# A fused causal filter and two feed-forward layers: layer two's ELU as a negated relu, an exponential and one VectorE pass, its low-part sums on GpSimd, a lag of four units, plain low parts in the first two stages, and the filter's taps on new dates

## The chip, the cores and the metric

The kernel runs on one core of one Trainium2 chip. The metric is the device time of one launch in microseconds (us). The core's engines run side by side, each from its own queue in order: TensorE (PE, matrix products, with PEld for its weight loads), VectorE (DVE), ScalarE (ACT), GpSimd (POOL) and SyncE (SP, which here only issues DMAs). Semaphores order them.

## What is computed

`x` has 2 sequences of 4096 tokens with 192 channels. A causal filter of 7 taps runs along the tokens, with softmax weights for each of 8 groups of channels. Then come two feed-forward layers of width 2048, the first with SiLU and the second with ELU.

```python
w = softmax(weight, axis=-1)                          # 8 heads x 7 taps
x = filter(x, w).reshape(8192, 192)
h = x @ moe_w_in;   x = (h * sigmoid(h)) @ moe_w_out  # layer one
h = x @ moe2_w_in
g = np.where(h > 0, h, exp(minimum(h, 0)) - 1)        # layer two
return g @ moe2_w_out
```

## The kernel before

**Tiles and stages.** The 8192 tokens are 16 chunks of 512. A stage is one chunk through one layer; a group of 4 chunks goes through layer one (4 stages) and then through layer two (4 stages), so there are 32 stages: 0 to 3 layer one, 4 to 7 layer two, 8 to 11 layer one, and so on. A stage has 8 units, each 256 of the 2048 hidden columns as two halves of 128; there are 256 units, numbered u through the whole kernel.

**High and low parts.** Each fp32 factor is split into a part rounded to fp32r ("hi") and the remainder ("lo"); a product is made of hi by hi, hi by lo and lo by hi. The 192 channels are 128 and 64. All steady matmuls use 64 of the array's rows (`LOW` is partitions 0 to 63, `HIGH` 64 to 127), so one of each half runs at the same time.

**TensorE.** `first` (L873) makes a unit's hidden values in `hid`, two PSUM buffers used in turn: 9 matmuls for each half of the rows. `second` (L904) adds a unit's share of the output to three banks of `ring` (x, y, z): 9 matmuls for each half, of which the last of bank z uses `gsum`, the sum of the two halves of the low parts, with blocks of `w_out` that GpSimd made as differences (L375, L377, L379). `high_rows` and `low_rows` are two streams; they are issued alternately, HIGH 7 instructions ahead (`LEAD`). Period u of a stream is `second(v)` and then `first(u)`, with v = u - 3 up to unit 31 and u - 4 from then on (`second_of`). The queue is one and in order: a wait at any matmul stops both streams.

**From a unit's hidden values to its gates.** In layer one ACT computes SiLU of `hid` twice, to `g` (L522) and, rounded, to `ghi` (L490); DVE makes `glo` = g - ghi (L680) and `gsum` (L687). In layer two ACT computes exp to a gate buffer (L522; `g` or `stg`), DVE takes min(e, 1) - 1 (L693) and max(h, 0) + e (L696), ACT rounds that to `ghi` one unit later (L459), and DVE makes `glo` and `gsum`. `hid` of unit u is needed free for `first(u + 2)`; it is free when ACT has read it twice (layer one) or when L696 has read it (layer two). `ghi` and `glo` have three buffers (`NG`), `gsum` two.

**Emptying the banks.** When a stage's last `second` is done, ACT copies bank x to `main` (L431, L432), DVE adds bank y and a half of `main` into `tail` (L728 in layer one, L731 in layer two), ACT copies the rest of bank y to `main` (L436), which waits for that sum as the same rows of `main` are used, and DVE adds bank z (L742). The next stage's banks x, y, z are a free one, the old x and the old y. Layer one's results become layer two's input four stages later (L440, L447, L747, L753).

**The filter and the weights.** The filter of a chunk is 14 taps on DVE (7 of 512 columns to `mixa`, L595 and L583, and 7 of 256 to `mixb`), then ACT rounds (L410, L416) and DVE takes the low parts (`conv_low_a` L600, `conv_low_b` L607). A chunk with c % 4 not 0 does this in the stage before its own; each of the others has four stages for it. Weights come in 16 pieces, 8 for each layer; DVE makes their low parts (L615, L622, L628).

**The order of work** is written out by hand: each engine runs a loop over u, and lists (`tap_period`, `hi_a_period`, `SPLIT2`, `out_period`, `evac_period`, ...) say at which u a step is issued. SP's DMAs are sorted by the same dates.

## Time and profile before

| | us |
|---|---|
| median of 3 runs | 1103.42 (1102.8 to 1119.27) |
| the profiled execution | 1102.82 |
| its span in the trace | 1101.1 |

The profile is one execution, taken by the hardware. Busy times are sums over an engine's instructions; matmuls are pipelined and overlap, so a busy PE is not a PE at its peak. Behind a row of the trace, "[a <-X]" says that the engine idled a us before it and that X ended the wait. A row of the windows gives a stretch, its length, the busy us (x instructions) of PE, PEld, DVE, ACT and POOL, the granted clock as a share of full speed, the DMA share and GB/s.

### The profile page before, as it was taken

The page shows a single profiled execution, that of the slowest core. Times are in us where ns is not written, and L with a number is a line of the kernel's source. Part 1 is how long each engine was busy: PE and PEld are TensorE (multiplying, and loading weights), DVE is VectorE, ACT ScalarE, POOL GpSimd, SP SyncE. Part 2 cuts the span into 40 slices and gives each one's busy share as a digit, 9 for nine tenths or more (in the row PEclk, how much of TensorE's full clock was granted, in tenths as well). Part 3 has the DMA queues.
Part 4 walks back from the last instruction along what each step waited for, and adds up shares of the span by engine and source line. Part 5 has one row for each costly group of instructions (what it writes and reads, how often), then busy time and mean ns, then how long its engine had stood idle before and what let it go on. Part 6 is the DMA issues. An engine that isn't in the chain of part 4 may idle for free. (4 is left out here: it accounts for less than half of the span.)

```text
span 1101.1 us, 22309 instructions
## 1 busy us (share of the span) xinstructions
PE 1042.3 (95%) x9219; PEld 931.4 (85%) x9219; DVE 950.9 (86%) x1205; ACT 673.7 (61%) x808; POOL 29.1 (3%) x55
## 2 busy tenths in 40 slices
PE   8698899999999999999999999999999999999998
PEld 6587788788899999878889999978778999989887
DVE  8776689999988766999997886799999787689998
ACT  6555586555576666655566776655556667665554
POOL 3300020000000000000000000000000000000000
PEclk9899899999999999999999999999999999999999
DMA  6201110000110000000001000000010000000000
GB/s 182 71 8 32 32 35 1 15 2 15 30 30 1 16 16 1 1 16 15 21 10 30 16 13 4 2 1 15 16 30 15 16 1 1 1 1 16 15 6 25
DMA packets 19957, 21.47 MB, mean 20 GB/s; under 512 B 4496, under 2 KB 14736, under 8 KB 19856
## 3 DMA queue, kind: packets, MB, share of 16 engines
q1 hardware_dynamic: 19552, 19.64, 6.6%
q8 instruction: 74, 1.21, 0.5%
q10 hardware_dynamic: 304, 0.40, 0.1%
q14 instruction: 27, 0.22, 0.1%
HBM read 13.74 MB, written 6.29 MB: 18 GB/s over the span
## 5 line engine op out<-in xcount | busy, mean ns | idle before, releaser
L873 PE MATMUL hid<-xs,wi 64*128 64x512 f32 x4335 | 877.6, 380 | 42.1 <-DVE xs L607 25.8
L904 PE MATMUL ring<-ghi,wo 64*128 64x512 f32 x3054 | 774.9, 383 | 11.1 <-ACT main L436 7.1
L873 PEld LDWEIGHTS hid<-xs,wi 64*128 64x128 f32 x4335 | 692.2, 187 | 104.3 <-issue 46.4
L904 PEld LDWEIGHTS ring<-ghi,wo 64*128 64x128 f32 x3054 | 475.1, 187 | 43.1 <-ACT main L436 17.0
L904 PE MATMUL ring<-glo,wo 64*128 64x512 f32 x1018 | 384.9, 378 | 0.5 <-DVE glo L669 0.4
L522 ACT ACTIVATE g<-hid 128x1024 f32<-128x1024 f32 x213 | 217.7, 1022 | 191.6 <-PE hid L873 190.9
L680 DVE TENSOR_TENSOR glo<-g,ghi 128x1024 fp32r<-128x1024 f32 x214 | 261.7, 1223 | 49.1 <-ACT ghi L490 26.7
L687 DVE TENSOR_TENSOR gsum<-glo 128x512 fp32r<-128x512 f32 x255 | 176.4, 692 | 57.9 <-PE ring L904 53.4
L904 PEld LDWEIGHTS ring<-glo,wo 64*128 64x128 f32 x1018 | 190.3, 187 | 8.8 <-DVE glo L669 0.8
L490 ACT ACTIVATE ghi<-hid 128x1024 fp32r<-128x1024 f32 x125 | 127.4, 1019 | 109.8 <-PE ring L904 60.2
L904 PE MATMUL ring<-gsum,wo 64*128 64x512 f32 x509 | 192.6, 378 | 0.2 <-DVE gsum L687 0.2
L696 DVE SCALAR_TENSOR_TENSOR g<-hid,g 128x1024 f32<-128x1024 f32 x87 | 106.6, 1225 | 3.0
L904 PEld LDWEIGHTS ring<-gsum,wo 64*128 64x128 f32 x509 | 95.5, 188 | 5.0 <-DVE gsum L687 1.0
L459 ACT ACTIVATE ghi<-g 128x1024 fp32r<-128x1024 f32 x87 | 91.4, 1051 | 10.8 <-DVE g L696 10.1
L873 PE MATMUL hid<-xd,wi 64*128 64x512 f32 x255 | 96.6, 379 | 0.0
L522 ACT ACTIVATE stg<-hid 128x1024 f32<-128x1024 f32 x40 | 41.0, 1024 | 69.1 <-PE hid L873 69.0
L583 DVE SCALAR_TENSOR_TENSOR mixa<-xa,tap,mixa 128x512 f32<-128x512 f32 x95 | 71.2, 749 | 1.8
L693 DVE TENSOR_SCALAR g<-g 128x1024 f32<-128x1024 f32 x87 | 59.9, 688 | 0.7 <-ACT g L522 0.4
L696 DVE SCALAR_TENSOR_TENSOR stg<-hid,stg 128x1024 f32<-128x1024 f32 x40 | 49.0, 1225 | 1.4
L873 PEld LDWEIGHTS hid<-xd,wi 64*128 64x128 f32 x255 | 47.9, 188 | 1.8
L680 DVE TENSOR_TENSOR glo<-stg,ghi 128x1024 fp32r<-128x1024 f32 x40 | 48.6, 1216 | 0.0
L583 DVE SCALAR_TENSOR_TENSOR mixb<-xb,tap,mixb 128x256 f32<-128x256 f32 x90 | 43.5, 483 | 2.0
(76 smaller groups left out, 458.1 us busy)
## 6 DMA issues: line engine op xcount, KB each, us to landing
stg<-w_in SPq DMA_DIRECT2D x16, 256.0 KB, 3.2
outT<-main SPq DMA_DIRECT2D x16, 256.0 KB, 2.0
xa<-x_rows SPq DMA_DIRECT2D x15, 259.0 KB, 3.2
outT<-tail SPq DMA_DIRECT2D x16, 128.0 KB, 2.3
xb<-x_rows SPq DMA_DIRECT2D x30, 65.5 KB, 2.9
stg<-w_out SPq DMA_DIRECT2D x16, 96.0 KB, 2.3
stg<-w_out SPq DMA_DIRECT2D x16, 64.0 KB, 2.2
stg<-w_out SPq DMA_DIRECT2D x16, 32.0 KB, 2.4
```

The source lines that it names most:

```text
L459: eng.activation(ghi[:, u % NG, :], gate(u), ACT.Copy).then_inc(s_ghi2, 1)
L490: eng.activation(ghi[:, u % NG, :], hidden(u), ACT.Silu).then_inc(s_ghi1, 1)
L522: eng.activation(gate(u), hidden(u), fn).then_inc(s_fn, 1)
L583: eng.scalar_tensor_tensor(m, src, w, m, ALU.mult, ALU.add).then_inc(done, 1)
L680: eng.tensor_tensor(glo[:, u % NG, :], gate(u), ghi[:, u % NG, :].bitcast(F32), ALU.subtract).then_inc(s_glo, 1)
L687: eng.tensor_tensor(gsum[:, u % 2, :], glo[:, u % NG, 0:TOK].bitcast(F32), glo[:, u % NG, TOK:2 * TOK].bitcast(F32), ALU.add).then_inc(s_g ...
L693: eng.tensor_scalar(e, e, 1.0, -1.0, ALU.min, ALU.add).then_inc(s_em1, 1)
L696: eng.scalar_tensor_tensor(e, hid[u % 2][:, :], 0.0, e, ALU.max, ALU.add).then_inc(s_elu, 1)
L873: return eng.matmul(hidden_part(u, t), wt, in_turn(mv), start=start, stop=stop)
L904: return eng.matmul(to, wo[layer(s)][rows, j, k:k + P], in_turn(mv), start=rows != LOW and j == 0 and n == 0, stop=stop)
```

## The change

Layer two: ACT now makes relu(-h) into the gate buffer and then exp(-that) in place, and DVE makes max(e - 1, h) in one instruction; `gsum` of layer two is made by GpSimd. Layer one: ACT makes SiLU once and rounds it by a copy from the gate buffer, at the end of its list (`round_gate`); `hid` is free after the one SiLU; DVE makes `glo` and `gsum` at the end of its list. Units 0 to 15 and unit 255 use no `gsum`: `second` has there two plain low matmuls each in banks x and y and two in bank z, 10 for each half in place of 9. `second` lags by 4 units from the start. Bank x is copied to `tail`'s upper rows and `main` by ACT in layer one and by DVE in layer two, and the copy of bank y no longer waits for the sum. DVE makes a third of the differences of `w_out`, GpSimd the rest in four pairs of 128x256. ACT takes the first taps of both groups for most chunks; taps, conversions, weight pieces have new dates, and the third gate buffer lies in other slots of `stg`.

```diff
-    SHORT = 3
-    LONGER = GROUP * NPAIR
+    LAG = 4
+    OPENED = 3
+    PLAIN = 2 * NPAIR
...
-    def second_of(u):
-        if u == LONGER:
-            return None
-        return u - SHORT if u < LONGER else u - SHORT - 1
-
     def evac_period(s, k):
-        return NPAIR * (s + 1) - 1 + (SHORT - 1 if s < GROUP - 1 else SHORT) + k
+        return NPAIR * (s + 1) + LAG - 2 + k
...
         if c == 1:
-            return [2, 2, 3, 3, 3, 4, 4, 4, 5, 5, 5, 5, 5, 6][i]
+            return [1, 1, 2, 2, 3, 3, 3, 3, 4, 4, 4, 5, 5, 5][i]
         if c % GROUP == 0:
             return NPAIR * (stage_of(c, 0) - GROUP + i // 4) + (0, 1, 6, 7)[i % 4]
-        return NPAIR * (stage_of(c, 0) - 1) + [0, 0, 0, 1, 1, 1, 2, 3, 3, 4, 4, 4, 5, 5][i]
+        return NPAIR * (stage_of(c, 0) - 1) + [-2, -1, -1, 0, 0, 1, 1, 3, 4, 4, 4, 5, 5, 5][i]
...
         if c == 1:
-            return 5
-        return NPAIR * stage_of(c, 0) - (17 if c % GROUP == 0 else 5)
+            return 4
+        return NPAIR * stage_of(c, 0) - (17 if c % GROUP == 0 else 6)
...
         if c == 1:
-            return 6
+            return 4
...
         if c == 1:
-            return 7
-        return NPAIR * stage_of(c, 0) - (3 if c % GROUP == 0 else 1)
...
+            return 6
+        return NPAIR * stage_of(c, 0) - (3 if c % GROUP == 0 else 2)
...
+    def by_scalar(c, grp):
+        return c == 1 and grp == 1 or c % GROUP != 0 and c > 1
+
+    SPLIT2 = [9, 11, 13, 14, 22, 30, 32, 34]
...
-        return max(q - 1, 1) if q < 7 else 7
+        return SPLIT2[q - NPAIR] if q >= NPAIR else q + 1
+
+
+    def summed(v):
+        return PLAIN <= v < NUNIT - 1
+
+    def sums_before(v, l):
+        return sum(1 for i in range(v) if summed(i) and layer(i // NPAIR) == l)
...
-        gsum = sb("gsum", [P, 2, TOK], F32R)
+        gsum = sb("gsum", [P, NG, TOK], F32R)
...
-        spare = stg[:, :, :].rearrange("p q n -> p (q n)")[:, STG:STG + 2 * TOK]
+        spare = stg[:, :, :].rearrange("p q n -> p (q n)")[:, 0:2 * TOK]
...
+            def differences(l, half):
+                eng.wait_ge(s_woh, 2 * (l * NPAIR + 4 * half + 4))
+                for at, of, less in ((8, 0, 11), (13, 7, 10)):
+                    to, first, other = [wo[l][:, 4 * half:4 * half + 4, i * REST:(i + 1) * REST]
+                                        for i in (at, of, less)]
+                    eng.tensor_tensor(to, first.bitcast(F32), other.bitcast(F32), ALU.subtract).then_inc(s_wod, 1)
+
+            def gate_sum(u):
+                eng.wait_ge(s_glo, u + 1)
+                eng.wait_ge(s_mm2, u - NG + 1)
+                eng.tensor_tensor(gsum[:, u % NG, :], glo[:, u % NG, 0:TOK].bitcast(F32),
+                                  glo[:, u % NG, TOK:2 * TOK].bitcast(F32), ALU.add).then_inc(s_gsum[1], 1)
+
+            for l, half in ((0, 0), (0, 1), (1, 0)):
+                differences(l, half)
+            for u in range(NUNIT):
+                if layer(u // NPAIR) and summed(u):
+                    gate_sum(u)
+                if u == GROUP * NPAIR + 2:
+                    differences(1, 1)
...
+            def first_tap(c, grp):
...
+                    eng.wait_ge(s_chia, c)
+                    eng.wait_ge(s_xlo, 3 * c - 2)
+                    eng.activation(mixa[:, :], xa[:, c % 2, 0:TOK], ACT.Copy, scale=tap[:, 0, 0:1])\
+                       .then_inc(s_tapa, 1)
+
...
-                eng.activation(main[HIGH, :], bank_x(s)[LOW, :], ACT.Copy).then_inc(s_fromx, 1)
-                eng.activation(main[LOW, :], bank_x(s)[HIGH, :], ACT.Copy).then_inc(s_fromx, 1)
+
+
+            def from_x(s):
+                main_free(s)
+                eng.wait_ge(s_tail, s)
+                eng.wait_ge(s_x, NPAIR * (s + 1))
+                eng.activation(tail[HIGH, :], bank_x(s)[LOW, :], ACT.Copy).then_inc(s_fromx[0], 1)
+                eng.activation(main[LOW, :], bank_x(s)[HIGH, :], ACT.Copy).then_inc(s_fromx[0], 1)
 
             def from_y(s):
-                eng.wait_ge(s_tail, s + 1)
+                main_free(s)
+                eng.wait_ge(s_y, NPAIR * (s + 1))
                 eng.activation(main[HIGH, :], bank_y(s)[LOW, :], ACT.Copy).then_inc(s_fromy, 1)
...
-                    fn = ACT.Exp if layer(u // NPAIR) else ACT.Silu
...
+                        eng.activation(g[:, 0, TOK:2 * TOK], hidden_part(0, 1), ACT.Silu).then_inc(s_fn, 1)
+                    elif layer(u // NPAIR) == 0:
+                        eng.activation(gate(u), hidden(u), ACT.Silu).then_inc(s_fn, 1)
...
                     else:
-                        eng.activation(gate(u), hidden(u), fn).then_inc(s_fn, 1)
-                    if u == 1:
-                        eng.wait_ge(s_fn, 2)
-                        eng.activation(ghi[:, 1, :], g[:, 1, :], ACT.Copy).then_inc(s_ghi1, 1)
-                    if u >= LONGER:
-                        take_x(u)
+                        eng.activation(gate(u), hidden(u), ACT.Relu, scale=-1.0).then_inc(s_relu, 1)
+                        eng.wait_ge(s_relu, urank(u))
+                        eng.activation(gate(u), gate(u), ACT.Exp, scale=-1.0).then_inc(s_fn, 1)
+                    empty(u)
                     if after_next(u):
                         gate_hi(u - 1)
-                    for s in range(NSTAGE - 1):
-                        if evac_period(s, 0) == u:
-                            from_y(s)
 
...
-                if LONGER <= u < NUNIT and layer(u // NPAIR) == 0:
-                    silu_hi(u)
-
-            from_x(NSTAGE - 1)
+                if 0 < u < NUNIT and layer(u // NPAIR) == 0:
+                    round_gate(u)
...
+                eng.wait_ge(s_woh, 2 * q + 2)
+                eng.tensor_tensor(two(wo_at(q, 3, 2), 1), two(stg_out(q, 2, 2), 1),
+                                  two(wo_at(q, 0, 8), 7).bitcast(F32), ALU.subtract).then_inc(s_wol, 1)
...
-                if u >= 2:
-                    eng.wait_ge(s_mm2, u - 1)
-                eng.tensor_tensor(gsum[:, u % 2, :], glo[:, u % NG, 0:TOK].bitcast(F32),
-                                  glo[:, u % NG, TOK:2 * TOK].bitcast(F32), ALU.add).then_inc(s_gsum, 1)
+                eng.wait_ge(s_mm2, u - NG + 1)
+                eng.tensor_tensor(gsum[:, u % NG, :], glo[:, u % NG, 0:TOK].bitcast(F32),
+                                  glo[:, u % NG, TOK:2 * TOK].bitcast(F32), ALU.add).then_inc(s_gsum[0], 1)
...
             def elu(u):
                 e = gate(u)
                 eng.wait_ge(s_fn, u + 1)
-                eng.tensor_scalar(e, e, 1.0, -1.0, ALU.min, ALU.add).then_inc(s_em1, 1)
-                take_tail(u)
-                eng.wait_ge(s_em1, urank(u))
-                eng.scalar_tensor_tensor(e, hid[u % 2][:, :], 0.0, e, ALU.max, ALU.add).then_inc(s_elu, 1)
+                eng.scalar_tensor_tensor(e, e, -1.0, hid[u % 2][:, :], ALU.add, ALU.max).then_inc(s_elu, 1)
...
+                    eng.wait_ge(s_store, 32 * second_layer_before(s))
+
+            def tail_free(s):
                 if s:
                     eng.wait_ge(s_x2hi, 2 * first_layer_before(s))
                     eng.wait_ge(s_x2lo, 2 * first_layer_before(s))
                 if second_layer_before(s):
                     eng.wait_ge(s_store, 32 * second_layer_before(s))
...
+                main_free(s)
...
+                tail_free(s)
+                eng.wait_ge(s_y, NPAIR * (s + 1))
+                eng.wait_ge(s_fromx[layer(s)], from_x_before(s) + 1)
...
-                    eng.tensor_tensor(as_made(tail[HIGH, :]), by_sixteen(bank_y(s)[HIGH, :]),
-                                      by_sixteen(main[HIGH, :]), ALU.add).then_inc(s_tail, 1)
+                    eng.tensor_tensor(as_made(tail[LOW, :]), by_sixteen(bank_y(s)[HIGH, :]),
+                                      by_sixteen(tail[HIGH, :]), ALU.add).then_inc(s_tail, 1)
                 else:
-                    eng.tensor_tensor(tail[HIGH, :], bank_y(s)[HIGH, :], main[HIGH, :], ALU.add).then_inc(s_tail, 1)
+                    eng.tensor_tensor(tail[LOW, :], bank_y(s)[HIGH, :], tail[HIGH, :], ALU.add).then_inc(s_tail, 1)
 
             def take_tail(u):
                 for s in range(NSTAGE - 1):
                     if evac_period(s, 0) == u:
+                        if layer(s):
+                            from_x(s)
                         sum_tail(s)
...
-                if 0 < u < NUNIT and not after_next(u) and (u < LONGER or layer(u // NPAIR)):
-                    gate_sum(u - 1)
+                if u < NUNIT:
+                    take_tail(u)
...
+                elif u < NUNIT and layer(u // NPAIR):
+                    elu(u)
+                    if after_next(u):
+                        gate_low(u - 1)
+                elif u == 0:
...
-                if LONGER <= u < NUNIT and layer(u // NPAIR) == 0:
-                    gate_sum(u - 1)
+                if 0 < u < NUNIT and layer(u // NPAIR) == 0:
                     gate_low(u)
+                    if summed(u):
+                        gate_sum(u)
+            from_x(NSTAGE - 1)
...
                         eng.wait_ge(s_fn, u - 1)
-                        if u > 2:
-                            eng.wait_ge(s_ghi1, urank(u - 2) - 1)
...
-                    eng.wait_ge(s_fromx, 2 * s)
+                    eng.wait_ge(s_fromx[layer(s - 1)], from_x_before(s - 1) + 2)
 
             def z_free(s):
                 if s:
                     eng.wait_ge(s_fromy, s)
+                    eng.wait_ge(s_tail, s)
...
+            def second_banks(v):
+                if summed(v):
+                    return [[(9, "hi", 0), (6, "hi", 1), (12, "lo", 1)], [(0, "hi", 0), (11, "hi", 1), (8, "lo", 0)],
+                            [(2, "hi", 0), (4, "hi", 1), (10, "sum", 0)]]
+                return [[(9, "hi", 0), (6, "hi", 1), (9, "lo", 0), (6, "lo", 1)],
+                        [(0, "hi", 0), (11, "hi", 1), (0, "lo", 0), (11, "lo", 1)], [(2, "hi", 0), (4, "hi", 1)]]
+
             def second(v, rows, bank, n, stop=False):
                 s, j = divmod(v, NPAIR)
...
```

## Rows read from the trace of the kernel before

**Rows 1.** The page's first part: busy us, share of the span, instructions.
```profile
PE 1042.3 (95%) x9219; PEld 931.4 (85%) x9219; DVE 950.9 (86%) x1205; ACT 673.7 (61%) x808; POOL 29.1 (3%) x55
```
**Rows 2.** Timeline of PE alone, mid-run: start, us, instruction; one unit apart.
```profile
600.09 0.38 PE L904 MATMUL ring<-ghi,wo 64*128 64x512 f32 x1
...
603.98 0.38 PE L904 MATMUL ring<-ghi,wo 64*128 64x512 f32 x1
```
**Rows 3.** Windows: stages 0 to 3, stage 0 alone, stages 4-7, 12-15, 16-19.
```profile
15.70:163.70 148.00, 125.71 (x1048) 106.72 (x1046) 112.81 (x171) 91.53 (x134) 24.42 (x40) 0.92 0.18 49
15.70:45.00 29.30, 24.01 (x190) 18.96 (x188) 26.40 (x46) 17.92 (x31) 13.04 (x19) 0.94 0.43 121
163.70:297.20 133.50, 127.85 (x1142) 108.74 (x1140) 130.88 (x158) 77.15 (x88) 2.77 (x6) 1.00 0.04 13
429.10:562.90 133.80, 129.18 (x1156) 108.75 (x1155) 127.86 (x150) 76.03 (x84) 0.00 (x0) 1.00 0.05 13
562.90:694.80 131.90, 126.97 (x1155) 122.91 (x1153) 103.46 (x136) 87.58 (x102) 0.00 (x0) 1.00 0.05 13
```
**Rows 4.** Groups by line and shape, DVE, whole run.
```profile
L680 DVE TENSOR_TENSOR glo<-g,ghi 128x1024 fp32r<-128x1024 f32 x214 | 261.7, 1223 | 49.1 <-ACT ghi L490 26.7 <-ACT g L522 18.3 <-issue 3.6
L687 DVE TENSOR_TENSOR gsum<-glo 128x512 fp32r<-128x512 f32 x255 | 176.4, 692 | 57.9 <-PE ring L904 53.4
L696 DVE SCALAR_TENSOR_TENSOR g<-hid,g 128x1024 f32<-128x1024 f32 x87 | 106.6, 1225 | 3.0
L583 DVE SCALAR_TENSOR_TENSOR mixa<-xa,tap,mixa 128x512 f32<-128x512 f32 x95 | 71.2, 749 | 1.8
L693 DVE TENSOR_SCALAR g<-g 128x1024 f32<-128x1024 f32 x87 | 59.9, 688 | 0.7 <-ACT g L522 0.4
L731 DVE TENSOR_TENSOR tail<-ring,main 64x512 f32<-64x512 f32 x16 | 11.1, 695 | 1.0 <-PE ring L904 0.5
L628 DVE TENSOR_TENSOR wo<-stg,wo 128x256 fp32r<-128x256 f32 x16 | 8.1, 512 | 0.4 <-ACT wo L399 0.4
```
**Rows 5.** Timeline of DVE alone in stage 13, a stage of layer two.
```profile
480.23 1.23 DVE L696 SCALAR_TENSOR_TENSOR g<-hid,g 128x1024 f32<-128x1024 f32 x1
...
486.94 0.69 DVE L687 TENSOR_TENSOR gsum<-glo 128x512 fp32r<-128x512 f32 x1
...
490.67 0.69 DVE L687 TENSOR_TENSOR gsum<-glo 128x512 fp32r<-128x512 f32 x1
```
**Rows 6.** Timeline of ACT alone in the same stage.
```profile
475.60 1.02 ACT L522 ACTIVATE g<-hid 128x1024 f32<-128x1024 f32 x1 [2.42 <-PE hid L873]
476.64 0.59 ACT L431 ACTIVATE main<-ring 64x512 f32<-64x512 f32 x1
...
485.10 1.02 ACT L522 ACTIVATE g<-hid 128x1024 f32<-128x1024 f32 x1 [2.27 <-PE hid L873]
```
**Rows 7.** Groups by line and shape, ACT, whole run.
```profile
L459 ACT ACTIVATE ghi<-g 128x1024 fp32r<-128x1024 f32 x87 | 91.4, 1051 | 10.8 <-DVE g L696 10.1
...
L522 ACT ACT_TABLE_LOAD x7 | 9.0, 1283 | 0.4
```
**Rows 8.** Timeline of POOL alone, start of the kernel.
```profile
14.52 0.32 POOL L375 TENSOR_TENSOR wo<-stg,wo 128x64 fp32r<-128x64 f32 x1 [13.12 <-ACT wo L400]
...
15.27 0.64 POOL L379 TENSOR_TENSOR wo<-stg,wo 128x128 fp32r<-128x128 f32 x1
...
19.11 1.30 POOL L377 TENSOR_TENSOR wo<-stg,wo 128x64 fp32r<-128x64 f32 x1
```
**Rows 9.** Timeline of DVE alone in stage 0.
```profile
18.88 1.34 DVE L680 TENSOR_TENSOR glo<-g,ghi 128x1024 fp32r<-128x1024 f32 x1
...
53.75 0.56 DVE L607 SCALAR_TENSOR_TENSOR xs<-mixb,tstat,xs 64x256 fp32r<-64x256 f32 x1
```
**Rows 10.** Waits, whole run: who waited for whom, us in total, times, longest.
```profile
DVE glo L680 <- ACT ghi L490: 26.7, 41, 2.8
PE hid L873 <- DVE xs L607: 25.8, 12, 5.3
```

More of the change, by code:

```diff
@@ new lines, in high_rows @@
+                        for b, bank in enumerate(second_banks(v)):
+                            for n, (_, part, _) in enumerate(bank):
+                                if n == 0 and j == 0:
+                                    free[b](s)
+                                elif n == 0:
+                                    eng.wait_ge([s_x, s_y, s_mm2][b], v)
+                                if b == 0 and n == 2:
+                                    low_ready(v)
+                                    if summed(v):
+                                        differences_ready(v)
+                                if part == "sum":
+                                    sum_ready(v)
+                                last = second(v, HIGH, b, n)
+                                if n == len(bank) - 1:
+                                    last.then_inc([s_highx, s_highy, s_highz][b], 1)
+                                yield
@@ L1047, in second_whole @@
             def second_whole(v):
[L1048 removed]
+                end = v == NUNIT - 1
                 if end:
```

250 lines of the change are left out of this document (89 added, 161 removed).

## The prediction

> **What bounds the kernel now.** The page's first part comes first [rows 1]: PE is busy 95% of the span, DVE 86%, ACT 61% and GpSimd 3%. That does not say yet whether PE waits. The timeline of PE gives the measure: the same matmul returns after 603.98 - 600.09 = 3.89 us [rows 2], and a unit has 36 matmuls, so undisturbed PE needs 0.108 us for each (two run side by side). With that, each window's count of matmuls gives its loss [rows 3]. Stages 0 to 3: 148.0 - 1048 x 0.108 = 34.8 us. Stages 4 to 7: 133.5 - 123.3 = 10.2. Stages 12 to 15 (stages 20 to 23 repeat them): 133.8 - 124.8 = 9.0. Stages 16 to 19 (three such groups): 131.9 - 124.7 = 7.2. Together 34.8 + 10.2 + 18.0 + 21.6 = 84.6 us in which PE waited or ran at a lowered clock; the rest is PE's own work, the start and the end.
>
> What it waits for differs. In layer two DVE is the limit: 127.86 us busy of 133.8 [rows 3], and one unit of exp - 1, max, low part and sum takes 490.67 - 486.94 = 3.73 us there [rows 5] against PE's 3.89, so each tap (0.75 us, [rows 4]) or emptied bank puts DVE behind. In layer one the starts of the stages wait for the filter's low parts: PE waited 25.8 us in 12 waits for L607 [rows 10]. In stages 0 to 3 both come together, DVE is busy 26.40 of stage 0's 29.30 us, and the granted clock averages 0.92 where the later groups have 1.00 [rows 3].
>
> **The change in layer two.** DVE loses L693 (0.69) and `gsum` (0.69) and keeps one pass of L696's size (1.225) and `glo` (1.22) [rows 4]: 2.4 us a unit in place of 3.73. A stage adds two copies out of a bank, which have no row; bounds are 0.5 (L628, 256 columns) and 0.7 (L731, out of the same bank) [rows 4], and I take 0.65. With the two sums of the banks (0.7 each) and 4 taps, a stage is 8 x 2.4 + 1.3 + 1.4 + 3.0 = 24.9 us of PE's 31.1: DVE is no longer the limit.
>
> ACT gains a pass. Relu and exp have no rows of their own in this form; SiLU and exp out of PSUM take 1.02 [rows 6] and a copy out of SBUF 1.05 [rows 7], so a unit has 1.02 + 1.05 + 1.05 = 3.1 us of 3.89. It fits, but the path through `hid` grows longer, and this is what is late next: from the start of relu to the end of DVE's pass it is 1.02 + 1.05 + 1.23 and two hand-overs. ACT behind its own result starts 0.02 us later (475.60 + 1.02, then 476.64, [rows 6]); I take 0.05 for each, 3.4 in all. What PE tolerates can be read in stage 13: DVE's pass ended at 480.23 + 1.23 = 481.46 [rows 5], and ACT, which had waited 2.27 us for PE, started the unit two later at 485.10 [rows 6], 3.64 us on. Two units take 7.78, so up to 7.78 - 3.64 = 4.1 us cost nothing. 3.4 fits with 0.7 to spare. Where a stage's banks are emptied DVE starts its pass about 0.5 later, which still fits.
>
> It doesn't fit where layer one passes to layer two. The first exp loads a table (1.283 us, [rows 7]), 0.6 over; two units later ACT has 1.2 + 0.6 us of bank copies between exp and the rounding, then the next input's rounding, and is late by about 1.5 over the next two. I take 2.0 us for each such passage, and 4.6 for the first, where the last two weight pieces fall in the same units. With 0.4 for each other stage: stages 4 to 7 take 124.4 + 4.6 = 129.0 (32 x 3.89 = 124.4), against 133.5: -4.5. Stages 12 to 15 and 20 to 23 take 124.4 + 2.0 + 1.2 = 127.6, against 133.8: -6.2 each. The last layer-two group has no taps to lose; I give it -0.5.
>
> **GpSimd's sums.** Their price is not in the trace: 512 columns contiguous. From below, 128x64 took 0.32 [rows 8], and from there to 128 columns in 0.64 is 5 ns a column at most: 512 columns would be 2.6. A third of that slope cannot be excluded: 1.1. I take 1.6, between them and nearer the lower, as the 128-column row writes two separate blocks. The sum is wanted at the ninth slot of `second`, four units on. Counted from the start of a unit's period: its hidden values are done at 5.8 (25 pairs of matmuls of 0.216, and 0.38 for the last, [rows 2]); the rounding and `glo` follow the next unit's pass, 3.89 + 3.4 + 1.2 later, at 14.3; the sum is wanted at 4 x 3.89 + 8 x 0.216 = 17.3. So nearly 3 us hide it: 1.6 costs nothing, 2.6 nearly nothing, and a tap that goes ahead of it (0.75) would make 2.6 late by 0.6, a quarter of it in each unit, as the loop through `second` spans four.
>
> The two engines do hold each other up: GpSimd's 64 columns at 19.11 took 1.30 in place of 0.32 [rows 8], while DVE's low part ran from 18.88 to 20.22 in 1.34 in place of 1.22 [rows 4, 9]. The Trainium skill says why (SBUF — State Buffer, "Who interferes with whom"): a DVE instruction with two SBUF inputs and a GpSimd instruction that reads SBUF hold one shared port pair exclusively, and whoever starts first blocks the other. By that rule the sums could stop DVE's next `glo` for 1.6 us a unit, which speaks against the change. By the rows the sum starts just behind `glo`, and the next instruction of that kind is due 2.6 us later, so it blocks at most a tap.
>
> **The change in layer one.** ACT's second SiLU becomes a copy (1.05 for 1.02), nothing. `hid` is free one pass earlier; bank y's copy no longer waits for DVE's sum; the filter's taps start two units earlier, two of 14 go to ACT, and `conv_low_b` comes one unit earlier. ACT's fullest units (six copies of about 0.5, or both bank copies with a conversion) are 4.6 to 4.8 us, 0.9 over, and the next unit recovers that, as `hid` is already free. The DMAs of layer two's weights move with their dates from units 15 to 31 to units 9 to 34; SP has only loads of `x` and stores besides, each slot is refilled a unit or more ahead, so I cost them at nothing; if one came late, the first passage would lose its landing time. So the wait for L607 goes, and the one behind bank y. I leave 1.5 of 7.2 us in each of three groups: 131.9 - 125.9 = -6.0 each, -18 together.
>
> **Stages 0 to 3.** Work: 16 units with one more pair of matmuls, 16 x 0.216 = +3.5; one unit's `second` falls behind the window by the longer lag, -1.9; 113.2 + 1.6 = 114.8. DVE's queue sets when the first stage ends. Before, chunk 1's last filter part ended at 53.75 + 0.56 = 54.3 [rows 9]. Of that, eight sums go (8 x 0.69 = 5.5), five pairs of differences of `w_out` come from GpSimd (about 0.4 each, by L628's 0.51 for twice the columns [rows 4]: +2.0), `glo` of one unit and two of L628 go behind it (-2.2), and the waits of `glo` for ACT's second SiLU (26.7 us in 41 over the run, up to 2.8, [rows 10]) no longer stand before the taps: two of them here, about -5. That gives 54.3 - 10.7 = 43.6, when PE paced by itself would want it at about 42: PE waits 1.6 there, in place of 5.3 [rows 10], and about as long for each of three weight pieces before, which stand in the same queue. In stages 1 to 3 DVE's list is no longer than PE's 4.1 or 3.89 a unit. I give the waits and the clock 9 us: 124 in place of 148, -24.
>
> **The sum.** -24 - 4.5 - 12.4 - 18 - 0.5 = -59.4. The span becomes 1101.1 - 59.4 = 1041.7; the profiled execution took 1102.82, 1.7 more than its span, so 1043.4, and I say 1043. The median of the runs, 1103.42, is 0.6 above that execution.
>
> **Rivals.** *Late sums.* GpSimd needs 2.6 us or more, or is held up by DVE: late by 0.6, 0.15 a unit, 127 units, 19 us: 1062. For it speaks GpSimd's 1.30-us row [rows 8], against it the 3 us of cover. Chance 0.17.
>
> *The start stays.* DVE's list in stages 0 and 1 is still late at each stage's start, half of the 24 us remains: 1055. For it speaks DVE's 26.40 us of 29.30 [rows 3]. Chance 0.13.
>
> *The path through hid.* If the hand-overs are 0.5 rather than 0.05, the path is 4.3 to 4.6; what is over 4.1 is paid half in each unit, 0.25 x 127 = 32 us: 1075. Chance 0.08.
>
> *Slower: a table for relu.* If relu and exp lay in different tables, each unit of layer two would load twice: 3.1 + 2 x 1.283 = 5.7 us a unit on ACT [rows 7], 1.8 over PE's 3.89, so 127 x 1.8 = 230 us: 1273. It decides from 0.8 us of loads a unit on, so from the first. Against it: copies stand between exps and SiLUs all through the run, and there are only the 7 loads behind L522, one at each passage between the layers [rows 7]. The Trainium skill (ScalarE: Activation LUTs, "Table sets: the hidden batching unit") says that cheap functions such as relu are in every set; by that no load is added and the sum stands. No row here shows a relu. Chance 0.05.
>
> **How the numbers follow.** The forecast has 0.57 and its own range 1029 to 1057: below, all of layer one's and layer two's losses but the passages go; above, the first stages keep 10 more. Low stays at 1029; the upper end takes in late sums and the start, and most of the longer path: 1073. About 2% is what a measurement of this kernel can tell from no change, here 1081 to 1125. Faster by more than that are the forecast, late sums, the start, and most of the path: 0.88. Same: 0.06, a part of the path and of mixtures. Slower: 0.06, the table and a sum longer than 3.9 us, which would make GpSimd the limit.
>
> **What would show it.** Layer-two windows near 127 us with DVE under 105 busy; the sum's mean under 2.6 us on POOL; relu's line at 1.02 and no more table loads than before; no wait of `first` for L607 over 1 us outside stage 0; stages 0 to 3 in about 124. A GpSimd line with a mean over 2.6, or long waits of PE for `gsum` or for the new L696, would make it wrong.

## The result and the profile after

The changed kernel takes 1045.34 us (median of four runs, 1043.17 to 1046.07) against 1103.11 for the kernel before: a ratio of 0.9478 with a 95% interval of 0.9456 to 0.9499, so 58 us or 5.2% less. One of the four runs of the kernel before, 1119.27, was in a slower state and is left out of the ratio. The profiled execution's span is 1042.4 us.

The busy line of the changed kernel, the page's first part (engine, busy us, share of the span, instructions); it answers to [rows 1]:

```profile
PE 1022.5 (98%) x9252; PEld 949.7 (91%) x9252; DVE 804.6 (77%) x960; ACT 803.7 (77%) x925; POOL 193.7 (19%) x142
```

VectorE is no longer close to the bound; ScalarE and VectorE now carry the same, and GpSimd has a fifth of the span in work. By stages, as [rows 3], the windows of the changed kernel (stages 0 to 3, 4 to 7, 12 to 15, 16 to 19; columns: stretch, length, busy us of PE, PEld, DVE, ACT, POOL with counts, granted clock, DMA share, GB/s):

```profile
15.70:136.20 120.50, 117.43 (x1072) 113.85 (x1072) 102.91 (x165) 94.32 (x135) 6.35 (x6) 1.00 0.23 60
136.20:264.90 128.70, 126.24 (x1156) 113.92 (x1154) 98.11 (x107) 107.20 (x116) 45.09 (x31) 1.00 0.05 14
393.50:520.40 126.90, 125.91 (x1154) 109.47 (x1152) 94.21 (x97) 105.17 (x110) 42.62 (x29) 1.00 0.05 14
520.40:649.00 128.60, 126.54 (x1154) 125.28 (x1152) 103.00 (x127) 91.34 (x107) 4.72 (x3) 0.99 0.05 14
```

Set beside the terms of the prediction, with the windows that are not shown read in the same way:

| stretch | before | predicted | after |
|---|---|---|---|
| stages 0 to 3 | 148.0 | 124 | 120.5 |
| stages 4 to 7 | 133.5 | 129.0 | 128.7 |
| stages 12 to 15, 20 to 23 | 133.8 each | 127.6 each | 126.9, 127.0 |
| stages 8 to 11, 16 to 19, 24 to 27 | 131.9 each | 125.9 each | 128.6, 128.6, 126.9 |
| the last group and the end | 140.6 | 140.1 | 139.5 |

The differences from the prediction are -3.5, -0.3, -1.3, +6.4 and -0.6: together +0.7, which is the 1042.4 in place of 1041.7. The total owes its closeness to two misses of opposite sign. They show when one goes from groups to stages: of the four stages of a layer-one group, three now take the undisturbed 8 x 3.89 us, to within 0.1, and the first one loses 4.3, 4.3 and 2.6 us.

The groups of instructions of the changed kernel (engine, tile, shape, count; busy and mean ns; idle before them and what ended it):

```profile
L715 DVE SCALAR_TENSOR_TENSOR g<-g,hid 128x1024 f32<-128x1024 f32 x87 | 106.2, 1220 | 78.6 <-ACT g L549 78.2
L602 DVE SCALAR_TENSOR_TENSOR mixa<-xa,tap,mixa 128x512 f32<-128x512 f32 x95 | 76.8, 809 | 1.4
L549 ACT ACTIVATE g<-g 128x1024 f32<-128x1024 f32 x87 | 92.1, 1058 | 2.7
L547 ACT ACTIVATE g<-hid 128x1024 f32<-128x1024 f32 x87 | 89.2, 1025 | 50.9 <-PE hid L900 50.4
L549 ACT ACT_TABLE_LOAD x4 | 5.1, 1283 | 0.1
L387 POOL TENSOR_TENSOR gsum<-glo 128x512 fp32r<-128x512 f32 x127 | 184.3, 1451 | 774.5 <-DVE glo L702 774.5
```

The relu (L547) costs 1.025, the exponential behind it 1.058, VectorE's one pass (L715) 1.22. No table is loaded ahead of a relu: the four loads at L549 are those of the first exponential of each layer-two group. VectorE's idle time before its pass is new (78.2 us before L715, against 3.0 before L696 [rows 4]): it now waits for ScalarE, where before it was the one waited for. GpSimd's sum takes 1.45 us on average.

The path through `hid`, in stage 14, from the timelines of ScalarE and VectorE of the changed kernel (start, duration, line; in brackets the idle time before it):

```profile
465.89 1.02 ACT L547 ACTIVATE stg<-hid 128x1024 f32<-128x1024 f32 x1 [0.81 <-PE hid L900]
466.94 1.07 ACT L549 ACTIVATE stg<-stg 128x1024 f32<-128x1024 f32 x1
...
469.77 1.02 ACT L547 ACTIVATE g<-hid 128x1024 f32<-128x1024 f32 x1 [0.82 <-PE hid L900]
```

```profile
468.05 1.22 DVE L715 SCALAR_TENSOR_TENSOR stg<-stg,hid 128x1024 f32<-128x1024 f32 x1 [1.14 <-ACT stg L549]
...
472.27 0.69 DVE L763 TENSOR_TENSOR tail<-ring,tail 64x512 f32<-64x512 f32 x1
473.00 1.22 DVE L715 SCALAR_TENSOR_TENSOR g<-g,hid 128x1024 f32<-128x1024 f32 x1
```

From relu's start to the pass's end it is 469.27 - 465.89 = 3.38 us. In the next unit, with bank x's two copies and the sum into `tail` ahead of it on VectorE, the pass ends at 474.22; its relu began at 469.77, so 4.45, over the 4.1 that [rows 5, 6] gave as free. The second to fourth stage of each layer-two group that still has taps loses 0.2 to 0.5 us: in each of stages 6, 7, 14 and 15 one weight load of TensorE waits 0.4 us for such a pass (here at 474.27). Stages 29 and 30, which have no taps, lose nothing.

**The passage from layer two to layer one** is where the prediction saw nothing. VectorE's timeline at the start of stage 16 in the changed kernel:

```profile
525.28 2.43 DVE L602 SCALAR_TENSOR_TENSOR mixa<-xa,tap,mixa 128x512 f32<-128x512 f32 x2
...
528.77 2.43 DVE L602 SCALAR_TENSOR_TENSOR mixa<-xa,tap,mixa 128x512 f32<-128x512 f32 x2
...
532.98 1.53 DVE L602 SCALAR_TENSOR_TENSOR mixa<-xa,tap,mixa 128x512 f32<-128x512 f32 x2
...
535.68 0.69 DVE L708 TENSOR_TENSOR gsum<-glo 128x512 fp32r<-128x512 f32 x1
536.40 0.68 DVE L752 COPY tail<-ring 64x512 f32<-64x512 f32 x1
537.12 0.69 DVE L753 COPY main<-ring 64x512 f32<-64x512 f32 x1
```

GpSimd's timeline there, and TensorE's:

```profile
525.45 1.72 POOL L387 TENSOR_TENSOR gsum<-glo 128x512 fp32r<-128x512 f32 x1 [1.80 <-DVE glo L702]
```

```profile
537.86 0.48 PE L933 MATMUL ring<-ghi,wo 64*128 64x512 f32 x1 [2.06 <-DVE main L753]
```

VectorE has two taps (chunk 9's) in each of three units on end there, and in the first two of them one tap of the pair meets one of layer two's last GpSimd sums (525.45, 528.93) and is held: 2.43 us for two that take 1.53 without a sum. Behind these, and behind `glo` and `gsum` of layer one, VectorE comes to the two copies of bank x of stage 15 only at 536.40, and `second` for stage 16 wants that bank. TensorE stands 2.06 us. Then the clock falls: a window that begins 1.3 us behind the wait's end, and one at the same place of stage 24, where TensorE had waited 2.08 us:

```profile
539.20:542.60 3.40, 3.40 (x19) 3.14 (x16) 2.54 (x4) 1.16 (x3) 0.00 (x0) 0.51 0.38 116
794.60:798.00 3.40, 3.40 (x34) 3.40 (x32) 3.12 (x5) 2.31 (x3) 0.00 (x0) 1.00 0.39 118
```

At stage 16 the granted clock is 0.51 of full speed, the lower of its two levels (1.2 and 2.4 GHz), and 19 matmuls run where 34 run at stage 24. The stage with the wait alone loses 2.6 us (stage 24), those with wait and lowered clock 4.3 (stages 8 and 16).

### The profile page after: what moved, and what is told of

Its sections match the earlier page's. It is cut to its first block, busy times and chain, and to the rows that moved or that the text cites. A ratio compares the mean times of both kernels' runs of the same rounds, so it can differ in the third digit from the quotient of the medians.

```text
span 1042.4 us, 22418 instructions
## 1 busy us (share of the span) xinstructions
PE 1022.5 (98%) x9252; PEld 949.7 (91%) x9252; DVE 804.6 (77%) x960; ACT 803.7 (77%) x925; POOL 193.7 (19%) x142
## 4 chain that ended last, share of the span: by engine, by line
PE 84%; DVE 7%; issue 4%; ACT 3%; SPq 1%; DMA 1%; DVEq 0%; ACTq 0%
PE hid L900 42%; PE ring L933 42%; DVE glo L702 2%; DVE g L715 1%; DVE mixa L602 1%; ACT g L549 1%; ACT g L547 1%; DVE main L753 0%; DVE tail L752 0%; DMA stg<-w_in 0%; DVE wi L641 0%; DVE stg L715 0%; ACT stg L547 0%; SPq L334 0%; ACT tail L455 0%
## 5 line engine op out<-in xcount | busy, mean ns | idle before, releaser
L933 PEld LDWEIGHTS ring<-ghi,wo 64*128 64x128 f32 x3054 | 486.1, 186 | 30.5 <-DVE main L753 7.4
L933 PE MATMUL ring<-glo,wo 64*128 64x512 f32 x1084 | 396.4, 377 | 0.0
L387 POOL TENSOR_TENSOR gsum<-glo 128x512 fp32r<-128x512 f32 x127 | 184.3, 1451 | 774.5 <-DVE glo L702 774.5
L933 PEld LDWEIGHTS ring<-glo,wo 64*128 64x128 f32 x1084 | 201.6, 186 | 6.8 <-DVE glo L730 0.4
L542 ACT ACTIVATE g<-hid 128x1024 f32<-128x1024 f32 x126 | 128.7, 1022 | 76.9 <-PE hid L900 74.3
L933 PE MATMUL ring<-gsum,wo 64*128 64x512 f32 x476 | 179.7, 378 | 0.0
L516 ACT ACTIVATE ghi<-g 128x1024 fp32r<-128x1024 f32 x127 | 133.6, 1052 | 55.2 <-PE ring L933 54.4
L715 DVE SCALAR_TENSOR_TENSOR g<-g,hid 128x1024 f32<-128x1024 f32 x87 | 106.2, 1220 | 78.6 <-ACT g L549 78.2
L547 ACT ACTIVATE g<-hid 128x1024 f32<-128x1024 f32 x87 | 89.2, 1025 | 50.9 <-PE hid L900 50.4
L549 ACT ACTIVATE g<-g 128x1024 f32<-128x1024 f32 x87 | 92.1, 1058 | 2.7
L484 ACT ACTIVATE ghi<-g 128x1024 fp32r<-128x1024 f32 x87 | 91.2, 1049 | 1.6 <-DVE g L715 1.3
L715 DVE SCALAR_TENSOR_TENSOR stg<-stg,hid 128x1024 f32<-128x1024 f32 x40 | 48.8, 1220 | 41.6 <-ACT stg L549 41.3
L708 DVE TENSOR_TENSOR gsum<-glo 128x512 fp32r<-128x512 f32 x112 | 77.5, 692 | 3.8
L602 DVE SCALAR_TENSOR_TENSOR mixa<-xa,tap,mixa 128x512 f32<-128x512 f32 x95 | 76.8, 809 | 1.4
L547 ACT ACTIVATE stg<-hid 128x1024 f32<-128x1024 f32 x40 | 40.8, 1021 | 26.5 <-PE hid L900 26.2
```

The costliest lines, as they stand in the source:

```text
L387: eng.tensor_tensor(gsum[:, u % NG, :], glo[:, u % NG, 0:TOK].bitcast(F32), glo[:, u % NG, TOK:2 * TOK].bitcast(F32), ALU.add).then_inc(s_ ...
L484: eng.activation(ghi[:, u % NG, :], gate(u), ACT.Copy).then_inc(s_ghi2, 1)
L516: eng.activation(ghi[:, u % NG, :], gate(u), ACT.Copy).then_inc(s_ghi1, 1)
L542: eng.activation(gate(u), hidden(u), ACT.Silu).then_inc(s_fn, 1)
L547: eng.activation(gate(u), hidden(u), ACT.Relu, scale=-1.0).then_inc(s_relu, 1)
L549: eng.activation(gate(u), gate(u), ACT.Exp, scale=-1.0).then_inc(s_fn, 1)
```

## The experiments

All kernels below are the changed kernel with one edit, unless it is said otherwise, compared with the kernel before (about 1102.5 us). Stage losses are the length of a stage less 8 x 3.89 us.

**1. Layer two's sums back on VectorE.**

```diff
-                if layer(u // NPAIR) and summed(u):      # GpSimd's loop
-                    gate_sum(u)
...
                     gate_low(u - 1)                      # VectorE's loop, layer two
+                    gate_sum(u - 1)
```

(at both places where VectorE makes that low part, with the semaphore to match)

> The changed kernel with layer two's low-part sums back on VectorE (behind glo, as before); everything else as changed. Theory A (layer two lost time only because VectorE's list of 3.73 us a unit left no room): VectorE has 2.4 + 0.6 = 3.0 us a unit, 8 x 3.0 + 1.4 + 1.4 + 3.0 = 29.8 us a stage of PE's 31.1, so nearly all of the gain stays: 1042 to 1051 us, layer-two windows of four stages 127 to 129 us, and the taps of 512 columns are back at 0.75 us. Rival B (the banks and passages make VectorE late, and only both halves together give the room): about half of layer two's gain goes, 1055 to 1062.

Measured: 1050.63, ratio 0.9531 (0.9516 to 0.9545). The first theory's range held it. Stages of layer two that lost 0.2 to 0.5 lose 1.0 to 1.2. A group, and the taps of layer one's filter without a sum beside them (windows and lines of this kernel):

```profile
395.80:525.00 129.20, 127.31 (x1156) 109.28 (x1155) 113.39 (x126) 105.17 (x110) 0.00 (x0) 1.00 0.05 14
```

```profile
L594 DVE SCALAR_TENSOR_TENSOR mixa<-xa,tap,mixa 128x512 f32<-128x512 f32 x95 | 71.4, 752 | 1.4
```

VectorE is busy 113.39 of 129.20 us, still with room; the sums' move is worth about 5 us. The taps' mean falls from 809 to 752 ns, so GpSimd's sums do hold taps, by 95 x 0.057 = 5.4 us over the run. In the changed kernel's timeline that is six taps of 1.65 us, and all six stand at the passages from layer two to layer one, two at each, in the queue ahead of bank x's copies. Putting the sums back on VectorE does not cure the loss there: stages 8, 16 and 24 of this kernel still lose 3.9, 2.2 and 2.2 us, with waits of 1.8 for 2.06, as the sums themselves now stand in that queue.

**2. The ELU as before (exponential, two VectorE passes), the sums still on GpSimd.**

```diff
-                        eng.activation(gate(u), hidden(u), ACT.Relu, scale=-1.0).then_inc(s_relu, 1)
-                        eng.wait_ge(s_relu, urank(u))
-                        eng.activation(gate(u), gate(u), ACT.Exp, scale=-1.0).then_inc(s_fn, 1)
+                        eng.activation(gate(u), hidden(u), ACT.Exp).then_inc(s_fn, 1)
...
-                eng.scalar_tensor_tensor(e, e, -1.0, hid[u % 2][:, :], ALU.add, ALU.max).then_inc(s_elu, 1)
+                eng.tensor_scalar(e, e, 1.0, -1.0, ALU.min, ALU.add).then_inc(s_relu, 1)
+                eng.wait_ge(s_relu, urank(u))
+                eng.scalar_tensor_tensor(e, hid[u % 2][:, :], 0.0, e, ALU.max, ALU.add).then_inc(s_elu, 1)
```

> The changed kernel with the ELU of before (exp straight from hid on ScalarE, min and add, then max and add on VectorE); the sums stay on GpSimd. Theory A: VectorE again at 3.0 us a unit, ScalarE one pass of 1.06 shorter, path through hid 3.0 instead of 3.4: 1040 to 1049. Rival B (both halves needed): 1055 to 1062. Taps behind glo stay at 1.65 us, as GpSimd's sum starts first.

Measured: 1085.31, ratio 0.9843 (0.9828 to 0.9857). Both theories were far off.

**3. Both undone.** The edits of the last two kernels together.

> The changed kernel with both halves undone in layer two: ELU of before and sums on VectorE; lag, bank copies, layer one, start and dates as changed. Theory A: VectorE again at 3.73 us a unit plus taps and now two bank copies, 8 x 3.73 + 2.8 + 3.0 = 35.6 us a stage where it has taps: four-stage windows 136 to 142 us, 1075 to 1095 in all. Rival C (layer two gained by the lag and the bank order, not by VectorE's load): 1045 to 1055.

Measured: 1085.63, ratio 0.9853 (0.9836 to 0.987), as the first theory had it. The surprise lies beside it: with the old ELU it makes no difference that the runs can tell who does the sums (1085.31 and 1085.63). A layer-two group in kernel 2 and in kernel 3 (windows of each):

```profile
405.70:544.40 138.70, 130.22 (x1154) 107.63 (x1152) 131.35 (x127) 74.14 (x79) 44.40 (x29) 1.00 0.05 13
```

```profile
404.80:543.20 138.40, 130.31 (x1156) 109.61 (x1155) 132.25 (x156) 73.76 (x79) 0.00 (x0) 1.00 0.05 13
```

Kernel 2 has 29 instructions fewer on VectorE, and VectorE is as busy as in kernel 3. The group of the min-and-add pass, in kernel 2 and in kernel 3:

```profile
L713 DVE TENSOR_SCALAR g<-g 128x1024 f32<-128x1024 f32 x87 | 105.2, 1209 | 10.6 <-ACT g L547 9.9
```

```profile
L705 DVE TENSOR_SCALAR g<-g 128x1024 f32<-128x1024 f32 x87 | 59.8, 687 | 5.6 <-ACT g L539 5.3
```

It takes 0.687 us without sums on GpSimd and 1.209 on average with them. The timelines of VectorE and GpSimd in kernel 2 show how:

```profile
481.84 1.77 DVE L713 TENSOR_SCALAR g<-g 128x1024 f32<-128x1024 f32 x1
...
490.90 0.69 DVE L752 COPY tail<-ring 64x512 f32<-64x512 f32 x1
...
493.07 0.69 DVE L713 TENSOR_SCALAR g<-g 128x1024 f32<-128x1024 f32 x1
```

```profile
481.74 1.32 POOL L387 TENSOR_TENSOR gsum<-glo 128x512 fp32r<-128x512 f32 x1 [3.02 <-DVE glo L700]
...
490.56 1.45 POOL L387 TENSOR_TENSOR gsum<-glo 128x512 fp32r<-128x512 f32 x1 [3.02 <-DVE glo L700]
```

The pass that begins 0.1 us behind the sum's start ends 0.55 behind the sum's end: it stood still for most of the sum, and ran when that was done. The copy out of PSUM at 490.90 runs beside a sum in its usual 0.69, and so does the pass at 493.07, when no sum runs. So most of what VectorE saves by the sum's going (0.69) it pays back in the next unit's first pass (0.52 on average). The Trainium skill (SBUF — State Buffer, "Who interferes with whom") lists `tensor_scalar` among the operations that can take the shared port pair, and says that an instruction with at most one SBUF input outside the two-port modes does not contend. The rows agree with both: the one-input pass over SBUF stands, and the new ELU's pass, with one input in SBUF and one in PSUM, keeps its 1.22.

The four kernels make a square. Old ELU: 1085.6 with the sums on VectorE, 1085.3 on GpSimd. New ELU: 1050.6 and 1045.3. The ELU alone is worth 35 us, the sums alone 0.3, the sums behind the new ELU 5.3.

Kernel 3 also says why the undos add up to more than the 58 us: its layer-two groups take 138.4 where the kernel before took 133.8 [rows 3]. The changed kernel has given VectorE the copies of bank x in layer two, 8 instructions a group at 0.69, or 5.5 us, and with the old ELU VectorE, busy 132.25 of the 138.4, has no room for them. That is reckoned; no run gave ScalarE these copies back beside the old ELU.

**4. ScalarE copies bank x at the passages from layer two to layer one.**

```diff
+        def x_by_scalar(s):
+            return layer(s) == 0 or s % (2 * GROUP) == 2 * GROUP - 1 and s < NSTAGE - 1
...
-                        if layer(s) == 0:       # ScalarE's loop
+                        if x_by_scalar(s):
...
-                        if layer(s):            # VectorE's loop
+                        if not x_by_scalar(s):
```

> The changed kernel, but where layer two passes to layer one (stages 7, 15, 23) ScalarE and not VectorE copies bank x. The trace of the changed kernel has PE waiting 2.4 us there for VectorE's second copy, which stands behind glo, a sum and slowed taps, and about 2 us at a lowered clock behind two of the three. Theory A: all of that goes, 3 x 2.4 + 2 x 2 = 11 us, to 1034. Rival D (ScalarE, late there by a table load, only moves the wait to bank z or to the rounding): 1041 to 1045.

Measured: 1037.23, ratio 0.9407 (0.9393 to 0.9421). The waits for bank x's copies on VectorE are gone from the list, and stages 8, 16 and 24 lose 1.1 to 1.2 us in place of 4.3, 4.3 and 2.6. That shows the queue of VectorE to be the cause. The 8 us come from three places. Of the 1.1 that stay in each of these stages, 0.8 is again a wait for the same queue, now for VectorE's sum into `tail`, which stands behind the same `glo` and `gsum` (TensorE of this kernel; three such waits, 2.4 us together):

```profile
534.02 0.70 PE L936 MATMUL ring<-ghi,wo 64*128 64x512 f32 x4 [0.80 <-DVE tail L766]
```

**5. The filter on its old dates.**

```diff
-        return NPAIR * (stage_of(c, 0) - 1) + [-2, -1, -1, 0, 0, 1, 1, 3, 4, 4, 4, 5, 5, 5][i]
+        return NPAIR * (stage_of(c, 0) - 1) + [0, 0, 0, 1, 1, 1, 2, 3, 3, 4, 4, 4, 5, 5][i]
...
-        return NPAIR * stage_of(c, 0) - (17 if c % GROUP == 0 else 6)
+        return NPAIR * stage_of(c, 0) - (17 if c % GROUP == 0 else 5)
...
-        return NPAIR * stage_of(c, 0) - (3 if c % GROUP == 0 else 2)
+        return NPAIR * stage_of(c, 0) - (3 if c % GROUP == 0 else 1)
```

> The changed kernel with the filter's dates of before for the chunks that have one stage for it (taps from the start of the stage, conv_hi_a one unit later, conv_low_b one unit later). Theory A (layer one's stages lost their time to conv_low_b standing too late): PE waits for L626 again at 11 stage starts, 1.2 to 1.6 us each, and the last taps push the sums: 1045 + 11 x 1.4 = 1060, between 1055 and 1068. Rival E (the earlier freeing of hid and the bank copies took the loss away, the dates are slack): 1043 to 1048.

Measured: 1074.91, ratio 0.9748 (0.9732 to 0.9765), more than the first theory gave. The list of waits of this kernel:

```profile
PE hid L900 <- DVE xs L626: 23.3, 12, 3.0
```

Those are the 12 waits of [rows 10], one for each chunk with c % 4 not 0: the old dates bring back the old wait, nearly to the microsecond (25.8 before). The time is longer than the wait by what follows it. Stages 17 to 19 of this kernel, a window:

```profile
568.40:671.90 103.50, 97.43 (x868) 95.81 (x866) 73.84 (x93) 68.28 (x81) 0.00 (x0) 0.97 0.04 9
```

The clock averages 0.97 there, where the changed kernel's layer-one stages away from the passages have 1.00. Each of the nine stages 9 to 11, 17 to 19 and 25 to 27 loses 2.2 to 4.0 us, of which 1.9 (23.3 / 12, the mean) is the wait. How much of the rest is the clock was not separated.

**6. Plain low parts in the first stage alone.**

```diff
-    PLAIN = 2 * NPAIR
+    PLAIN = NPAIR
```

> The changed kernel with plain low parts in the first stage alone; the second stage uses sums again, on VectorE. PE has 8 x 0.216 = 1.7 us less to do, VectorE 8 x 0.6 = 4.8 us more in units 8 to 15. Theory A (VectorE sets the pace there): stages 0 to 3 become 2 to 5 us longer, 1047 to 1050. Rival F (PE's longer units set the pace in stage 1, VectorE has room): 1.7 us shorter, 1043 to 1044.

Measured: 1047.78, ratio 0.9508 (0.9494 to 0.9522). As expected; the start of this kernel, a window of stages 0 to 3:

```profile
15.70:140.60 124.90, 117.81 (x1056) 112.98 (x1054) 107.99 (x173) 94.50 (x135) 6.04 (x6) 0.99 0.22 58
```

It is 4.4 us longer with 16 matmuls fewer: in stage 1 the eight sums cost VectorE 8 x 0.69 = 5.5 us, and stage 2's start, which waits for VectorE's list, loses 5.0 in place of 1.8. The total grows by 2.4 only; in its profiled execution the passages lose 1.8 us less (2.6, 2.6 and 4.2).

**7. A lag of three.**

```diff
-    LAG = 4
+    LAG = 3
```

> The changed kernel with a lag of three units instead of four. By the prediction's dates a unit's low part of layer two is done 14.3 us after its period begins and would be wanted at 12.1, its sum is done at 15.7 and wanted at 13.4. Theory A (the lag is what hides ScalarE's longer path): PE is late by 2.2 to 2.3 us in each loop of three units, 0.75 a unit, 127 units, +95 us: 1120 to 1160, all of it in layer two. Rival G (the lag is spare): 1043 to 1055.

Measured: 1284.27, ratio 1.1658 (1.1636 to 1.168). The direction was right, the size far off. The timelines of ScalarE, VectorE and TensorE of this kernel over one unit:

```profile
594.53 1.02 ACT L547 ACTIVATE stg<-hid 128x1024 f32<-128x1024 f32 x1 [2.70 <-PE hid L900]
...
600.29 1.02 ACT L547 ACTIVATE g<-hid 128x1024 f32<-128x1024 f32 x1 [2.70 <-PE hid L900]
```

```profile
596.68 1.22 DVE L715 SCALAR_TENSOR_TENSOR stg<-stg,hid 128x1024 f32<-128x1024 f32 x1 [3.00 <-ACT stg L549]
597.82 1.22 DVE L702 TENSOR_TENSOR glo<-g,ghi 128x1024 fp32r<-128x1024 f32 x1
```

```profile
599.09 0.48 PE L933 MATMUL ring<-glo,wo 64*128 64x512 f32 x1 [0.75 <-DVE glo L702]
```

A layer-two unit takes 5.76 us; layer one keeps its 3.89. In layer two the rounding and the low part of a unit are issued behind the next unit's relu, exponential and pass, so they wait for the next unit's hidden values. From relu's start at 594.53 it is 4.51 us to the end of that low part (599.04), and the first matmul that reads it starts at 599.09 (TensorE's weight loads wait for `glo` 128 times in the run, 143.5 us). It is one of HIGH's, which are issued 7 instructions ahead, so LOW's last matmuls of `first` stand behind it in TensorE's queue. Those finish the hidden values that the next relu, at 600.29, waits for. With a lag of three the loop therefore closes in one unit, and 5.76 us is what it takes. The lateness expected, 2.2, was near the 1.87 measured (5.76 - 3.89); that it would be paid once in three units was wrong, it is paid in each. With a lag of four the same matmul stands one unit later, the loop has two units or 7.78 us, and some 2.0 us are to spare. The changed kernel's trace agrees: in stage 30, where TensorE loses nothing, a low part ends at 975.42, and TensorE loads the first weights to be used with it at 977.38.

**8. The second SiLU back in layer one.**

```diff
-                eng.activation(ghi[:, u % NG, :], gate(u), ACT.Copy).then_inc(s_ghi1, 1)
+                eng.activation(ghi[:, u % NG, :], hidden(u), ACT.Silu).then_inc(s_ghi1, 1)
```

(with TensorE's waits for a free `hid` moved behind it)

> The changed kernel with layer one's rounding as a second SiLU out of hid, as before, in the place of the copy, so that hid is free only behind it. Theory A (in layer one the dates and the bank copies took the loss away; hid was never late by more than it could bear: free 3.05 us after it is made, where 4.1 are borne): 1044 to 1050, a few us where ScalarE's list is full. Rival E (the earlier freeing of hid is what layer one gained by): 1060 or more.

Measured: 1054.2, ratio 0.9562 (0.9534 to 0.959), between the two theories. The start and the waits of this kernel:

```profile
15.70:144.10 128.40, 121.72 (x1068) 117.15 (x1066) 103.08 (x164) 93.14 (x135) 5.73 (x6) 0.96 0.21 57
```

```profile
PE hid L902 <- ACT ghi L515: 9.4, 16, 3.0
```

The start grows by 8, at a granted clock of 0.96, and stages 9, 10, 17, 18, 25 and 26 by 1.0 each, though ScalarE does the same number of instructions. The span grows by 12.5 in the profiled execution, the slowest of the four (1050.26 to 1056.62), and the median by 8.9: freeing `hid` early is an edit of its own, worth 5 to 11 us by these runs.

**9. The copies of bank x swapped at both passages.** Kernel 4, and VectorE instead of ScalarE for the last layer-one stage of each group.

```diff
+        def x_by_scalar(s):
+            return s % (2 * GROUP) < GROUP - 1 or s % (2 * GROUP) == 2 * GROUP - 1 and s < NSTAGE - 1
```

> The changed kernel with the copies of bank x swapped at both passages: ScalarE where layer two passes to layer one (as in the run that did this alone, 1037), VectorE where layer one passes to layer two (stages 3, 11, 19, 27), where ScalarE has relu, exp, three bank copies and the rounding in one unit, 4.9 us, and PE lost 1.5 us in three units. Theory A (ScalarE's list is the limit at that passage): 0.5 to 0.8 us less at each of four, 1034 to 1035. Rival H (the bank sum stands before VectorE's pass on hid, so two copies more there cost what ScalarE gains): 1037 or more.

Measured: 1034.66, ratio 0.9386 (0.9373 to 0.9399), as the first theory had it. Stages 12, 20 and 28 lose 0.9, 0.9 and 0.8 us in place of 1.5.

**10. The last weight pieces earlier.** Kernel 9, and

```diff
-    SPLIT2 = [9, 11, 13, 14, 22, 30, 32, 34]
+    SPLIT2 = [9, 11, 13, 14, 22, 24, 28, 30]
```

> As the swap of both passages, and layer two's last three weight pieces are taken at units 24, 28 and 30 instead of 30, 32 and 34, out of the first layer-two stage and into two layer-one stages without a filter to make. Theory A (those pieces are why stage 4 loses 3.2 us where stages 12, 20 and 28 lose 1.5): 1.5 to 2 us less than the swap. Rival (they only move the loss into stage 3): the same as the swap within 0.5.

Measured: 1032.74, ratio 0.9367 (0.9354 to 0.938): the fastest of all, 12 us below the changed kernel. Stages 4 to 7 in kernel 9 and in this one (windows):

```profile
135.90:264.30 128.40, 126.15 (x1154) 114.05 (x1152) 99.44 (x109) 105.96 (x114) 45.12 (x31) 1.00 0.05 14
```

```profile
136.10:262.60 126.50, 125.74 (x1156) 114.34 (x1154) 96.21 (x99) 104.33 (x108) 44.09 (x31) 1.00 0.05 14
```

Stage 4 loses 1.0 us in place of 3.0, and stage 3, which takes the pieces over, loses nothing.

**11. The changed kernel once more**, beside the last two.

> The changed kernel itself, unaltered, beside the two, as their measure: 1044 to 1046 us; stages 16 and 24 lose 2 to 4 us each at the passage out of layer two.

Measured: 1044.52, ratio 0.9472 (0.9459 to 0.9485). In this execution stage 16 lost 2.6 and stage 24 4.1, where the first had 4.3 and 2.6: which passages the lowered clock follows differs from one execution to the next, the wait itself does not.

## Why the prediction held, and where it did not

**What bounds the kernel.** Right: VectorE in layer two, the filter's dates in layer one. Kernels 3 and 5 bring back a large loss in each of the two places alone. That both together were the limit in stages 0 to 3 is shown in part only: kernel 6 shows VectorE's share, but the largest loss found there (kernel 8) is `hid` freed late.

**Layer two.** The sum of passes (2.4 us for VectorE, 3.1 for ScalarE) and the path of 3.4 (measured 3.38) were right. That bank emptying "still fits" was not: VectorE's pass starts about 1.1 later there and not 0.5, the path is 4.45, and 0.2 to 0.5 us go in each such stage. The 0.4 that the sum gave each stage covered it by another name. The passages into layer two were taken at 2.0 and cost 1.5, of which 0.6 are ScalarE's copies of bank x (kernel 9); the first was taken at 4.6 and cost 3.2, and kernel 10 confirms that the last weight pieces make the difference. That stages 4 to 7 came out at 128.7 for 129.0 is in part luck: the sum there leaves out the three times 0.4 that it gives the other groups, and stages 5 to 7 do lose 1.0 together.

**GpSimd's sums.** The price, 1.6, was near the measured 1.45 (1.28 at the least), and nothing was late for a sum. Two things were not seen, neither of which moved the total by much. The first is that the removed L693 and the removed `gsum` were charged as two independent 0.69s. Together they gave what was said; one by one they are not independent, as L693's kind of pass is just what a GpSimd sum holds up. The sums pay because the ELU's change takes that pass away; kernel 2 shows that they pay nothing without it. The prediction looked for the next instruction with two inputs in SBUF only. The second is that "it blocks at most a tap" was taken to cost nothing. Six of the 95 long taps of L602 take 1.65 us in place of 0.75, and all six stand at the passages out of layer two, where VectorE's queue was late.

**The lag's loop.** "A quarter of it in each unit, as the loop through `second` spans four" was wrong. By the order of the queue the loop through the sum, which is wanted at the ninth slot, spans three units, and the loop through the low part, wanted at the third, spans two; kernel 7 shows the latter with one unit less. It didn't come to that, as sum and low part were early enough: in stage 30 of the changed kernel a sum ends at 976.78 and TensorE loads weights for it at 978.67.

**Layer one.** "The wait for L607 goes": right, and more so than said, as the three later stages of each group lose nothing where 1.5 us a group had been left. Missed was the stage before them. The prediction counted that bank x's copy goes to VectorE in layer two and priced it within the layer-two stages. It didn't follow the last of these copies into the next stage, where layer one's `glo`, `gsum` and two taps a unit stand ahead of it in the same queue: a moved step has to be priced at each place where it is issued. Kernel 4 takes it away and gets 8 us.

**Stages 0 to 3.** -24 was said, -27.5 measured. PE's wait for the filter's low part there is 0.9 us in two waits (1.6 was said), that for weight pieces 1.5 in two, and the clock stays at 1.00; the 9 us left for waits and clock are about 5.7 (120.5 less the 114.8 of work). Undone alone in the changed kernel, the one SiLU is worth 8 us there, the second plain stage 4.4, the lag 4.7 (125.2 in kernel 7, of which about 1.9 is one unit's `second` that the shorter lag brings into the window). The dates of chunk 1 and the plain parts of stage 0 weren't tried alone, so the rest stays unassigned.

**The rivals.** Late sums: the sum is 1.45, and TensorE's list of waits has none for it. The start stays: it didn't. The path through `hid`: hand-overs of 0.03 to 0.04 in the rows above, far from 0.5. A table for relu: none, by the loads; the Trainium skill (ScalarE: Activation LUTs, "Table sets: the hidden batching unit") says that cheap functions such as relu are in every set, and the trace agrees: four loads in front of exponentials, none in front of the relus.

## What to carry to other kernels

Before work goes from VectorE to GpSimd, look at which VectorE instruction comes next, not only at how long GpSimd takes: a `tensor_scalar` over SBUF stood still for most of a GpSimd sum, and a pass with one input in PSUM did not. Price a moved step at every place where it is issued, the first unit behind a passage between two kinds of stages above all, as the queue ahead of it is another one there. And compare group by group, then stage by stage: here a total within 3 us of the prediction hid a loss of 6.4 and a gain of 3.5 that had not been foreseen.
